# First attention scores in eight 64-row by 32-column matmuls per token half, and the first x block split in four pieces

## The edit

The first scores are computed in the shape of the second ones. k and p are laid out on the host so that heads 0 to 3 stand in the upper 64 rows and heads 4 to 7 in the lower 64. `scores1(b, t)` takes the token half t of all eight heads: eight matmuls of 64 rows by 32 columns over 288 tokens, straight from `PT`. `PB`, `place_p`, its semaphore and its zeroing are gone. Both head halves of a token half stand in the two banks at once, so for batches 1 to 7 ACT and DVE copy them out to `E0` in SBUF (`copy_s1`, at m = 4 and 6), and `max1` and `exp1` work there; for the first batch they still read PSUM. k is loaded by token half, in runs of 1152 bytes where they were 2304. The steps of the attention move: `scores1` from m = 5 and 7 to 4 and 6, transposes from 9 and 11 to 10 and 13, `packed` from 13 to 15, `packed_t` from 15 to 17, `scores2` from 18 to 19, and what follows by one step. The split of the second `w_in` moves six steps forward (ACT m = 6 to 21, DVE m = 7 to 22). The first x block is rounded and subtracted in four pieces of 128x512.

```diff
-    def s1_banks(n):
-        at0 = 2 * n if n < 2 else SIDE
-        return banks[:, at0:at0 + 2, 0:U1]
+    def s1_bank(b, n, t):
+        return 2 * n + t if b == 0 else SIDE + n
...
-                for g in range(GROUPS):
-                    wait(sp, s1_done, 2 * b - 1 + g if b else 0)
-                    sp.dma_start(K[:, 2 * g:2 * g + 2, :], rows[:, 2 * g:2 * g + 2, :]).then_inc(k_in[g], 16)
+                for t in range(2):
+                    wait(sp, s1_done, 2 * b - 1 + t if b else 0)
+                    sp.dma_start(K[:, :, t * U1:(t + 1) * U1], rows[:, :, t * U1:(t + 1) * U1]
+                                 ).then_inc(k_in[t], 16)
...
-            rounded(XB[:, 0, 0, :, :], XB_RAW[:, 0, 1, :, :]).then_inc(pool_own, 1)
-            pool.wait_ge(pool_own, 2 + FC + 1)
-            nc.gpsimd.tensor_tensor(XB[:, 0, 1, :, :], XB_RAW[:, 0, 1, :, :], read(XB[:, 0, 0, :, :]),
-                                    ALU.subtract).then_inc(xb_ready, 1)
+            for k in range(KX):
+                rounded(XB[:, 0, 0, k, :], XB_RAW[:, 0, 1, k, :]).then_inc(pool_own, 1)
+                pool.wait_ge(pool_own, 2 + FC + k + 1)
+                nc.gpsimd.tensor_tensor(XB[:, 0, 1, k, :], XB_RAW[:, 0, 1, k, :], read(XB[:, 0, 0, k, :]),
+                                        ALU.subtract).then_inc(xb_ready, 1)
...
-                for half in range(2):
-                    for a in range(2):
-                        last = nc.tensor.matmul(out[a * 2 * NP:(a + 1) * 2 * NP, half, :], PB[:, b % 2, 2 * g + a, :],
-                                                K[:, 2 * g + a, half * U1:(half + 1) * U1], start=True, stop=True)
+                for c in range(PAIRS):
+                    for n in range(GROUPS):
+                        rows = slice(n * D, (n + 1) * D)
+                        last = nc.tensor.matmul(banks[c * NP:(c + 1) * NP, s1_bank(b, n, t), 0:U1], PT[rows, b, c, :],
+                                                K[rows, c, t * U1:(t + 1) * U1], start=True, stop=True)
...
-                    if m == 7:
-                        pe.wait_ge(exp_done, nxt + 1)
-                        scores1(nxt + 1)
-                    if m == 9:
-                        pe.wait_ge(exp_done, nxt + 2)
+                    if m == 6:
+                        pe.wait_ge(s1_act, 2 * b + 1)
+                        pe.wait_ge(s1_dve, 2 * b + 1)
+                        scores1(b + 1, 1)
+                    if m == 10:
+                        pe.wait_ge(s1_act, 2 * b + 2)
+                        pe.wait_ge(s1_dve, 2 * b + 2)
                         transpose1(nxt)
...
+            def copy_s1(b, t):
+                act.wait_ge(s1_done, 2 * b + t + 1)
+                nc.scalar.copy(E0[:, 0, t * U1:(t + 1) * U1], banks[:, s1_bank(b, 0, t), 0:U1]).then_inc(s1_act, 1)
...
-                    if m == 6:
+                    if m == 9:
                         exp1(nxt)
-                    if m == 8:
+                    if m == 12:
                         exp1(nxt + 1)
```

125 lines of the change are left out of this document (60 added, 65 removed).

## What the kernel has to compute

```python
q, k, v: (8, 8, 576, 64)   p: (8, 8, 32, 64)
def sm_attn(qq, kk, vv):
    s = scale * np.matmul(qq, kk.transpose(0, 1, 3, 2))
    s = s - np.max(s, axis=-1, keepdims=True)
    a = np.exp(s)
    a = a / (np.sum(a, axis=-1, keepdims=True) + 1e-09)
    return np.matmul(a, vv)
p_packed = sm_attn(p, k, v)              # "first scores": p against k
out = sm_attn(q, p_packed, p_packed)     # "second scores": q against p_packed
x = out, heads side by side, (4608, 512)
h = x @ w_in;  x = (h - np.tanh(h)) @ w_out            # first block, 512 -> 2048 -> 512
h = x @ w_in2; y = (s * np.maximum(h, 0)**2 + b) @ w_out2   # second block
```

## Baseline

| | us |
|---|---|
| three runs | 1531.3, 1532.7, 1533.27 |
| median | 1532.7 |
| profiled execution, its own time | 1533.57 |
| span of the profiled execution | 1531.8 |
| TensorE busy (98% of the span) | 1506.6 |
| DVE, ACT, POOL busy | 645.5, 608.0, 164.8 |

### Profiler output for the unedited kernel

One profiled execution on the slowest core, in us unless ns is written; L12 is line 12 of the kernel. 1 busy time (PEld: TensorE's weight loads), 2 busy tenths in 40 slices (PEclk: granted clock), 3 DMA queues, 4 the chain that ended last, 5 costly groups with the idle time before them and its releaser, 6 DMA issues.

```text
span 1531.8 us, 22400 instructions
## 1 busy us (share of the span) xinstructions
PE 1506.6 (98%) x9376; PEld 1311.1 (86%) x9376; DVE 645.5 (42%) x1189; ACT 608.0 (40%) x1171; POOL 164.8 (11%) x105
## 2 busy tenths in 40 slices
PE   5999999999999999998999999999999999999999
PEld 2999999899999989998888888888888888888887
DVE  5655555545555554556522223232232323232222
ACT  3344343434434343444334334333333333333333
POOL 5600000000000000002930202020010202020000
PEclk8999999999999999999999999999999999999999
DMA  9402121030211101032200101010100101010000
GB/s 350 132 16 79 47 63 63 5 106 16 78 47 63 63 3 46 16 126 99 98 1 6 50 1 55 0 56 0 55 1 1 55 1 55 1 55 1 28 0 28
DMA packets 44788, 75.37 MB, mean 49 GB/s; under 512 B 1936, under 2 KB 18448, under 8 KB 44688
## 3 DMA queue, kind: packets, MB, share of 16 engines
q1 hardware_dynamic: 44688, 73.93, 14.6%
HBM read 55.05 MB, written 18.87 MB: 48 GB/s over the span
## 4 chain that ended last, share of the span: by engine, by line
PE 98%; DVE 1%; DMA 0%; ACT 0%; issue 0%; SPq 0%; DVEq 0%
PE banks L168 31%; PE banks L170 30%; PE banks L169 30%; PE banks L397 2%; PE banks L353 1%; PE banks L373 1%; PE banks L412 1%; PE banks L361 0%; DVE g_low L806 0%; DMA kT<-k_T 0%; DVE w_in_parts L734 0%; DVE m_parts L682 0%; PE banks L381 0%; PE banks L362 0%; DVE probs L698 0%; DVE probs L713 0%
## 5 line engine op out<-in xcount | busy, mean ns | idle before, releaser
L168 PE MATMUL banks<-g_high,w_out_parts 128*128 128x288 f32 (+1 forms) x1600 | 535.0, 334 | 4.6 <-DVE g_low L806 4.6
L170 PE MATMUL banks<-g_high,w_out_parts 128*128 128x288 f32 (+1 forms) x1600 | 526.4, 329 | 0.0
L169 PE MATMUL banks<-g_low,w_out_parts 128*128 128x288 f32 (+1 forms) x1600 | 526.3, 329 | 0.0
L168 PEld LDWEIGHTS banks<-g_high,w_out_parts 128*128 128x128 f32 x1600 | 300.8, 188 | 65.1 <-issue 37.3
L169 PEld LDWEIGHTS banks<-g_low,w_out_parts 128*128 128x128 f32 x1600 | 301.2, 188 | 22.7
L170 PEld LDWEIGHTS banks<-g_high,w_out_parts 128*128 128x128 f32 x1600 | 301.3, 188 | 22.3
L837 DVE TENSOR_TENSOR g<-banks,g 128x512 f32<-128x512 f32 x144 | 99.6, 692 | 334.3 <-ACT g L623 334.2
L623 ACT ACTIVATE g<-banks 128x512 f32<-128x512 f32 x144 | 86.2, 598 | 365.9 <-PE banks L170 365.9
L579 ACT ACTIVATE g<-banks 128x288 f32<-128x288 f32 x256 | 105.5, 412 | 308.0 <-PE banks L170 307.5
L170 PE MATMUL banks<-x_parts,w_in_parts 128*128 128x512 f32 x576 | 224.1, 389 | 0.0
L168 PE MATMUL banks<-x_parts,w_in_parts 128*128 128x512 f32 x576 | 224.1, 389 | 0.0
(11 more groups left out here) (65 smaller groups left out, 1135.3 us busy)
## 6 DMA issues: line engine op xcount, KB each, us to landing
kT<-k_T SPq DMA_DIRECT2D x16, 576.0 KB, 3.8
qT<-q_T SPq DMA_DIRECT2D x16, 576.0 KB, 6.0
x1T_scratch<-x_store SPq DMA_DIRECT2D x16, 576.0 KB, 3.2
x_raw<-x1T_scratch SPq DMA_DIRECT2D x9, 1024.0 KB, 6.5
v_rows<-v_rows SPq DMA_DIRECT2D x8, 1024.0 KB, 5.4
w_out_raw<-w_out SPq DMA_DIRECT2D x8, 1024.0 KB, 10.2
out_T<-y_store SPq DMA_DIRECT2D x8, 1024.0 KB, 8.7
w_in_rows<-w_in SPq DMA_DIRECT2D x4, 1024.0 KB, 14.6
```

Of the source, the lines that this page charges most:

```text
L168: nc.tensor.matmul(out, high, rhigh, start=first, stop=False)
L169: nc.tensor.matmul(out, high, rlow, start=False, stop=False)
L170: return nc.tensor.matmul(out, low, rhigh, start=False, stop=last)
```

## Expected

The prediction took TensorE as the bound, busy 1506.6 of 1531.8 us. From the profiled execution, 1533.57 - 6.6 - 7.4 + 0 + 2.5 = 1522.1 us, less 0.87 for the median: 1521.2 us, range 1516.7 to 1525.5.

## Timing with the edit

Faster: a run takes 0.74% less time than it did.

| | before | after |
|---|---|---|
| median (executions) | 1532.99 (4) | 1521.58 (4) |
| lowest, highest | 1531.3, 1534.02 | 1520.11, 1522.81 |
| profiled execution, its own time and span | 1533.57, 1531.8 | 1520.11, 1518.3 |

The ratio of the times is 0.9926, with a 95% interval from 0.9909 to 0.9943. The forecast was 1521.2 us; the kernel takes 0.4 us more. That closeness is in part luck: the four executions are 1520.11, 1520.47, 1522.69 and 1522.81, and the median is the middle of a gap between two pairs.

What follows compares the result with a forecast made beforehand.

Steps and rivals of the forecast that it cites:

- Term 1: First scores in batches 1 to 7: the new shape gives back 0.47 us in each of 14 blocks, -6.6 us.
- Term 2: Attention steps: the added copies out of PSUM and the moved steps stay hidden from TensorE, 0 us, at most +1.
- rival D: Attention steps: the longer chain through the copies ends after TensorE's wait in each of seven batches, 1536 us; chance 0.03.
- Term 3: Junction of the stages: x pieces and the moved `w_in` split remove TensorE's hole behind POOL's long instructions, -7.4 us.
- Rival B: Junction: part of the hole stays, DVE falls behind and TensorE waits 2 to 3 us, 1523.5 to 1525; chance 0.10.
- Term 4: Start: the shorter dense piece keeps the clock at 0.50 until the steps have begun, +2.5 us in all.
- Rival A: Start costs nothing: the clock rises after all, or earlier timed runs had no early rise either, 1518.2 us; chance 0.26.
- C: Pieces still shut DVE out (1528.6 us), or the new scores cost what the old did (1527.8 us); chance 0.08.

Runs made afterwards that it cites:

- exp_late: The changed kernel with the first exponential moved from step m = 9 to m = 10 on ACT; one execution of 1547.95 us.
- x_pieces_only: The kernel before the change with only the first x block rounded and subtracted in four pieces of 128x512; 1526.43 us, ratio 0.9964.
- x_whole: The changed kernel with the first x block whole again, the split of `w_in` staying early; 1524.28 us, ratio 0.9943.
- warm_before: The changed kernel with nine filler matmuls of the identity before the first scores, while TensorE waits for k; 1520.32 us, ratio 0.9914.
- after_again: The changed kernel run once more, unaltered, with five executions; 1522.22 us, ratio 0.9928.
- x_two: The changed kernel with the first x block in two pieces of 128x1024 instead of four; one execution of 1520.84 us.
- w_in_late: The changed kernel with only the split of the second `w_in` back at its old steps; 1523.3 us, ratio 0.9935.

## Afterwards

### Why the prediction was right

**Term 1, -6.6.** Measured 6.71 and 6.66 us by the two pairs of the table, and 0.85 us per block in the timeline. What made it a safe reading was that the profile of before already had a block of the very same shape. The bound of 0 was never near.

**Term 2, 0.** No copy is waited for: the list of waits has none, and the middle is shorter by the full 6.7 us although the copies are in it. The margin of 1.1 us stayed 1.1. exp_late shows what rival D would have cost: it needed a link that is one whole step late, and then costs not 1.9 but 3.6 us per batch, since each wait brings a fall of the clock. The prediction had priced D by the wait alone and left out the clock, so its price (1536) was too low.

**Term 3, -7.4.** Measured 7.2 us. Both parts of the working held: the pieces let DVE in between, and L734 had left the steps. The table shows how they share it: the pieces alone 6.6, the early split alone 3.4, both 7.2. The two are not added, since each takes away the same wait. The low parts were shorter (0.47 to 0.92 us) than the 1.5 that the earlier trace rows let me expect, and DVE never fell behind; with L735 still in the steps (x_pieces_only) they took 1.54. Both follow from when they begin. Each ends 0.3 us after the POOL instruction that runs at its start: 722.57 + 1.62 = 724.19 and 722.96 + 1.54 = 724.50 in x_pieces_only, 718.01 + 1.04 = 719.05 and 718.74 + 0.62 = 719.36 in after. Behind a held L734 or L735 the low part begins early in POOL's long subtraction; without it, it falls late into the short rounding. So the 1.5 was right for the order of the earlier trace rows and too much for the new one. Rival B's remnant of 2 to 3 us would have needed x whole (2.1 us in x_whole).

**Term 4, +2.5.** The cause was right, as warm_before shows, and the size is right for half of the profiles. With the early rise the start comes 0.4 to 1.35 us after before's 37.41, with the late one 2.7 to 2.95 after it; the first step, at 27.77 in before and expected 2.5 later, comes at 28.57 in after and at 30.62 in after_again. But one of its checks failed: the granted clock did not stay at 0.50 until the steps had begun. It rose at 13.4 to 15.0 us, or at 22.4 to 23.1, fell again at 23.7 to 26.5, before the first step, and came back at 31.5 to 36.7. The step that failed is "I expect the clock to stay at 0.50 until the steps have begun": the +3.0 priced the whole chain at half clock, and with the early rise only its first half ran so. The earlier second exponential came as worked out: 9.91 us, where 10.2 was forecast and 10.68 was before. The prediction also says that the trace of before has one rise of the clock; it has three, at 10.0, 33.9 and 733.6 us, and only the first of them lies in the start.

The rule of the Trainium skill (TensorE: Matmul & The Clock Gate, the HAM clock gate) that the prediction weighed agrees with these traces: less work in the first dense piece went with a rise at 13.4 to 23.1 us instead of 10.0 and 10.4 (before and x_pieces_only), and fillers with one at 4.9 to 7.7. The same section also says that the number of matmuls at the slow clock differs from run to run of the same kernel; after and after_again show that, with rises at 15.0 and 22.4 us.

**The sum.** The middle gives -6.7 - 7.2 = -13.9. The start adds 0.4 to 3.0, so -13.5 to -10.9. The times: 1520.11 to 1523.12 against a median of 1532.8 of all 38 executions of before (1531.3 to 1535.3), which is -12.7 to -9.7, or -10.6 by the medians (1522.22 of nine). That is 0.8 to 1.2 us less than the sum says. Most of it is the reference: the sum counts from the profiled execution of before, whose own time of 1533.57 lies 0.8 us above the median. From there the sum gives 1520.1 to 1522.7, and the executions are 1520.11 to 1523.12, within half a microsecond. What made that execution 0.8 us longer isn't known; its start of 37.41 is 0.65 later than that of x_pieces_only, where nothing of the start was changed, which would fit.

**Rival A** (1518.2) got 0.26. Its first half, an early rise, came true in four of the eight profiles, but not as early as before's 10.0, and so it saved 2 us of the 3; no execution came below 1520.11. **C** is out: 6.6 us came from each part.

### What to carry to other kernels

When a long instruction on POOL stands beside a short DVE instruction on the path, cut it, and take optional work off DVE in those steps; one cut may be enough, and the gains do not add. A block of side work is priced best from a block of the same shape in the same surroundings: 0.85 us on the path, of which only 0.48 was its own stream. Where an engine's dense piece before the first step gets shorter, count the clock as a cost of the start, and if the engine is waiting for its first transfer, let it work on something at hand; but let no filler run past the point where real work could begin.

### What the runs showed of the hardware

**Which DVE instructions POOL holds.** With POOL's 3.60 and 4.83 us instructions, DVE's subtraction of two SBUF inputs lasted 3.78 and 4.75 us, about as long as POOL's instruction; with 1.9 to 2.4 us pieces 1.0 to 1.4; with 1.04 and 1.39 us pieces 0.47 to 0.92. In the same stretches the subtraction with a PSUM input (L765 to L767) stayed at 0.44 to 0.46 us. The Trainium skill has the rule behind it in GPSIMD Engine Reference, Specifications: GpSimd and VectorE share SBUF interfaces, with contention for DVE instructions that have two SBUF inputs. The trace agrees. The runs also show how long the hold lasts: in the nine profiles read between 710 and 742 us, every low part that was held ended 0.30 to 0.33 us after the POOL instruction that was running when it began, whatever POOL's length, from 1.04 us in after over 1.9 to 2.4 in x_two to 4.83 in before. The pieces of `w_in`, 0.68 us by themselves, ended 0.54 to 0.56 after it. So the price was set by how much of POOL's instruction was left when DVE came.

**Pieces of POOL get shorter too.** POOL's 128x512 instructions took 1.26 and 1.62 us beside a busy DVE (x_pieces_only) and 1.04 and 1.39 beside a DVE with less to do (after). The eight of x took together 9.9 us, and the two whole ones 8.5.

**Waits of 2 us went with half clock.** In exp_late each wait of 1.9 us of TensorE, in an otherwise dense stream, was followed by 3.4 us at granted clock 0.50, seven times out of seven, where after has clock 1.00 throughout. x_whole has one more, 2.1 us of waiting and 3.4 us at 0.50, which began 1.4 us after the wait. The waits of 0.2 us in x_pieces_only and w_in_late brought no fall (clock 1.00 from 719 to 736). So in a dense stream a short wait cost itself, and one of 2 us nearly double.
